# Retention and a routed mixture of experts on one core: masks built from a triangle, rows scaled by head, new token groups, and four subtractions on GpSimd

**Trace summary.** One profiled execution on the slowest core, in us unless ns is written; L12 is line 12 of the kernel. 1 busy time (PEld: TensorE's weight loads), 2 busy tenths in 40 slices (PEclk: granted clock), 3 DMA queues, 4 the chain that ended last, 5 costly groups with the idle time before them and its releaser, 6 DMA issues.

```text
span 273.9 us, 5270 instructions
## 1 busy us (share of the span) xinstructions
PE 252.9 (92%) x2119; PEld 218.8 (80%) x2119; DVE 177.7 (65%) x356; ACT 116.7 (43%) x179; POOL 69.6 (25%) x65
## 2 busy tenths in 40 slices
PE   8699988998797799999999999999999999999980
PEld 4588777887694698798799889889878988987960
DVE  0433878998868468557756846758763785684750
ACT  1022435444436364447426616444742562552720
POOL 0454148473257400150140122013012001001101
PEclk9799999999999999999999999999999999999997
DMA  7999999954993477673792683668378087362100
GB/s 224 389 346 351 317 413 374 356 176 143 365 378 115 136 304 268 228 276 113 271 345 64 280 283 149 252 231 277 123 276 323 19 306 271 142 227 117 30 2 25
DMA packets 13401, 63.57 MB, mean 232 GB/s; under 512 B 2671, under 2 KB 2799, under 8 KB 11328
## 3 DMA queue, kind: packets, MB, share of 16 engines
q1 hardware_dynamic: 10096, 56.28, 57.0%
q0 software_dynamic: 3280, 6.94, 6.9%
HBM read 56.27 MB, written 11.10 MB: 246 GB/s over the span
## 4 chain that ended last, share of the span: by engine, by line
PE 73%; DVE 8%; issue 7%; DMA 5%; ACT 3%; SPq 1%; POOL 1%; POOLq 0%; ACTq 0%
PE ps L1194 20%; PE ps L1197 10%; PE ps L1170 9%; PE ps L1171 9%; PE ps L1172 9%; DMA q_and_k_by_dim<-qkv 5%; PE ps L1039 3%; DVE w_split L814 3%; PE ps L1029 3%; PE ps L1127 2%; PE ps L1160 2%; PE ps L1079 2%; ACT w_split L572 1%; PE ps L1053 1%; PE ps L1066 1%
## 5 line engine op out<-in xcount | busy, mean ns | idle before, releaser
L814 DVE TENSOR_TENSOR w_split<-w_raw,w_split 128x1024 fp32r<-128x1024 f32 x72 | 87.1, 1225 | 12.7 <-ACT w_split L588 8.3
L1194 PE MATMUL ps<-w_split,hT_parts 128*128 128x512 f32 (+1 forms) x256 | 83.9, 399 | 2.1 <-ACT hT_parts L616 2.0
L588 ACT CAST w_split<-w_raw 128x1024 fp32r<-128x1024 f32 x64 | 65.0, 1047 | 0.5 <-DMA w_raw<-w 0.5
L1170 PE MATMUL ps<-xT_parts,w_split 128*128 128x240 f32 x224 | 61.7, 276 | 1.7 <-issue 1.7
L1171 PE MATMUL ps<-xT_parts,w_split 128*128 128x240 f32 x224 | 61.3, 274 | 0.0
L1172 PE MATMUL ps<-xT_parts,w_split 128*128 128x240 f32 x224 | 61.3, 274 | 0.0
L1194 PEld LDWEIGHTS ps<-w_split,hT_parts 128*128 128x128 f32 (+1 forms) x256 | 46.5, 182 | 16.1 <-ACT hT_parts L616 4.0
L509 POOL DMA_INDIRECT out<-y_rows,scatter_idx x16 | 17.7, 1105 | 150.0 <-DVE y_rows L857 150.0
L1197 PE MATMUL ps<-w_split,hT_parts 128*128 128x512 f32 (+1 forms) x128 | 50.3, 393 | 0.0
L1170 PEld LDWEIGHTS ps<-xT_parts,w_split 128*128 128x128 f32 x224 | 42.3, 189 | 2.1 <-issue 1.9
L616 ACT ACTIVATE hT_parts<-ps 128x480 fp32r<-128x480 f32 x28 | 16.0, 572 | 62.9 <-PE ps L1172 62.9
(11 more groups left out here) (124 smaller groups left out, 294.6 us busy)
## 6 DMA issues: line engine op xcount, KB each, us to landing
w_raw<-w SPq DMA_DIRECT2D x16, 2048.0 KB, 8.7
q_and_k_by_dim<-qkv SPq DMA_DIRECT2D x12, 512.0 KB, 7.5
k_and_v_by_token<-qkv SPq DMA_DIRECT2D x12, 512.0 KB, 6.4
w_raw<-w SPq DMA_DIRECT2D x8, 512.0 KB, 8.4
x_rows_sorted<-x_sorted SPq DMA_DIRECT2D x9, 257.0 KB, 2.9
x_rows_sorted<-x_sorted SPq DMA_DIRECT2D x7, 224.9 KB
x_sorted<-ident_router SPq DMA_DIRECT2D x2, 257.0 KB, 6.7
c_attn_sb<-c_attn SPq DMA_DIRECT2D x1, 512.0 KB, 5.6
```

The lines of the kernel that those rows point to most:

```text
L588: nc.scalar.copy(ws[:, u % 2, 0, half, cols], raw[:, half, cols]).then_inc(w_hi[half], 1)
L814: V.tensor_tensor(ws[:, u % 2, 1, half, cols], raw[:, half, cols], ws[:, u % 2, 0, half, cols].bitcast(fp32), ALU.subtract).then_inc(w_lo[ ...
L1170: MM(to, ws[:, par, 0, 0, cols], xT[:, i, 0, 0:w], start=(i == 0), stop=False)
L1194: last = MM(to, hs, ws[:, par, 0, 1, cols], start=(part == 0 and f == 0), stop=(part == 1 and f == KF - 1))
```

**Old kernel.**

- median time: 276.42 us
- lowest, highest of 3: 275.29, 277.63 us
- profiled execution: own time: 275.93 us
- its span: 273.9 us
- granted TensorE clock, mean: 0.987
- PE busy: 252.9 us (92%)
- DVE busy: 177.7 us (65%)
- ACT busy: 116.7 us (43%)
- POOL busy: 69.6 us (25%)
- bytes read, written: 56.27 MB, 11.10 MB

**Task.**

```python
# retention, per head h: gamma = 1 - 2 ** (-5 - h)
state = gamma * state + outer(k[t], v[t])
x[t]  = (q[t] @ state) / sqrt(64)
# mixture of experts on x (tokens x 512)
logits = x @ w_gate                       # 8 columns
fresh_e = argmax(logits)
e = fresh_e if s == 0 or sigmoid(x @ w_local) < 0.5 else prev_e
out[s] = softmax(logits)[e] * (relu(x @ w1[e]) @ w2[e])
```

**Modification.**

1. The mask of 512 KB is no longer loaded. A triangle of 128 x 128 is, with a factor for each head and source position, and VectorE multiplies them once. The factor that depends on the target position is applied later: GpSimd's product of queries and decays is gone, TensorE reads the queries as they were loaded, and ScalarE copies the rows out of PSUM in eight multiplications, one per head, where there was one copy. The logits are kept per head and scaled by VectorE before they are summed.
2. Constants are loaded from ScalarE's queue, the queries and keys have four buffers instead of three, and values and keys by token are asked for ahead of queries.
3. The groups are 3-3-3-2-1 chunks instead of 3-3-2-2-2, and steps of the routing stand elsewhere on VectorE and TensorE.
4. The low parts of the four pieces of expert 0's second weights are subtracted on GpSimd, in chunks 8 to 11.
5. In unit 0 the first split of the next weights stands one step later, and VectorE's table of region ends stands behind the four pairs of unit 0.

```diff
-XL = P + NE + 1
+XL = P + 2 * (NE + 1)
+Q_SLOTS = 4
+PARTS = 6
-GROUPS = [(0, 1, 2), (3, 4, 5), (6, 7), (8, 9), (10, 11)]
+GROUPS = [(0, 1, 2), (3, 4, 5), (6, 7, 8), (9, 10), (11,)]
-SCATTERS = {6: (0, 1), 7: (2,), 9: (3, 4), 10: (5,), 11: (6, 7)}
+SCATTERS = {6: (0, 1), 7: (2,), 9: (3, 4), 10: (5,)}
...
# SyncE: loads
             load_qk(0)
-            sp.dma_start(ca[:, 0:MASK], c_attn[:, 0:MASK]).then_inc(mask_in, 16)
             load_kv(0)
-            sp.dma_start(ca[:, MASK:], c_attn[:, MASK:]).then_inc(dec_in, 16)
             load_qk(1)
             load_kv(1)
-            sp.dma_start(idw[:, :, :], ident_router.rearrange("p (n e) -> p n e", n=HP)).then_inc(idw_in, 16)
             load_qk(2)
             load_kv(2)
-            sp.dma_start(cr[:, :], c_route[:, :]).then_inc(cr_in, 16)
+            load_qk(3)
             for m in range(SLOTS, NX):
-                sp.wait_ge(sc_done, m - SLOTS + 1)
-                if later(m - SLOTS) > later(m - SLOTS - 1):
-                    sp.wait_ge(q_ready, later(m - SLOTS))
-                load_qk(m)
+                sp.wait_ge(y_done, m - SLOTS + 1)
+                load_kv(m)
+                if m + 1 < NX:
+                    load_qk(m + 1)
                 i = m - SLOTS
                 if i < 2 * PIECES:
                     load_piece(i // PIECES, i % PIECES)
-                sp.wait_ge(y_done, m - SLOTS + 1)
-                load_kv(m)
...
# GpSimd
-                nc.gpsimd.tensor_tensor(qd[:, m % 2, :, :], io_q[:, m % SLOTS, 0, :, :], q_dec,
-                                        ALU.mult).then_inc(q_ready, 1)
+            def split_low(i):
+                cols = slice(i * PIECE, (i + 1) * PIECE)
+                pool.wait_ge(w_hi[1], i + 1)
+                nc.gpsimd.tensor_tensor(ws[:, 0, 1, 1, cols], raw[:, 1, cols], ws[:, 0, 0, 1, cols].bitcast(fp32),
+                                        ALU.subtract).then_inc(w_lo[1], 1)
             for m in range(NX):
                 if m + 1 < NX:
-                    q_decayed(m + 1)
                     k_decayed(m + 1)
+                if m >= 8:
+                    split_low(m - 8)
                 if m in SCATTERS:
                     scatter_rows(SCATTERS[m])
...
# ScalarE
-                if m >= 4:
-                    act.wait_ge(less_ready, GROUP_OF[m - 4] + 1)
+                if m >= PARTS:
+                    act.wait_ge(less_ready, GROUP_OF[m - PARTS] + 1)
-                nc.scalar.copy(x_row(m)[:, 0:DM].rearrange("p (a m w) -> p a m w", a=2, m=2),
-                               xl_ps[:, :, :, 0:P]).then_inc(xr_ready, 1)
+                for h in range(H):
+                    n, r = h // 2, h % 2
+                    last = nc.scalar.mul(x_row(m)[:, h * D:(h + 1) * D], xl_ps[:, n // 2, n % 2, r * D:(r + 1) * D],
+                                         x_dec[:, h:h + 1])
+                last.then_inc(xr_ready, 1)
...
+            act.dma_start(ca[:, :], c_attn[:, :]).then_inc(dec_in, 16)
+            act.dma_start(idw[:, :, :], ident_router.rearrange("p (n e) -> p n e", n=HP)).then_inc(idw_in, 16)
+            act.dma_start(cr[:, :], c_route[:, :]).then_inc(cr_in, 16)
+            act.wait_ge(dec_in, 16)
...
-            for i in range(PAIRS):
+            low_parts(0, 0)
+            relu(0, 0)
+            for i in range(1, PAIRS):
+                split_hi(1, 0, i - 1)
                 low_parts(0, i)
-                split_hi(1, 0, i)
                 relu(0, i)
+            split_hi(1, 0, PIECES - 1)
...
# VectorE
+            for r in range(2):
+                V.tensor_tensor(mask[:, r, :, :], causal.unsqueeze(1).to_broadcast([P, HP, P]),
+                                s_decay[:, r, :].unsqueeze(2).to_broadcast([P, HP, P]), ALU.mult).then_inc(mask_ready, 1)
...
+                a = k.did(V.tensor_tensor(lgs[:, 0:n, :, :], lgp[:, at:at + n, :, :],
+                                          x_dec.unsqueeze(1).unsqueeze(3).to_broadcast([P, n, H, NE + 1]), ALU.mult))
+                k.wait(a)
+                a = k.did(V.tensor_reduce(lg[:, 0:n, :], lgs[:, 0:n, :, :].rearrange("p g h e -> p g e h"),
+                                          AX.X, ALU.add))
...
             for m in range(NX):
                 if m + 1 < NX:
                     masks(m + 1)
                 if m == 1:
                     route_setup()
-                if m >= 4:
+                for g, ms in enumerate(GROUPS):
+                    if ms[-1] + 4 == m:
+                        route_e(g)
+                if 4 <= m < 8:
                     split_lo(0, (m - 4) // PIECES, (m - 4) % PIECES)
                 if m + 1 < NX:
                     state(m + 1)
...
                     if ms[-1] + 3 == m:
                         route_c(g)
-                        route_d(g)
-                        route_e(g)
                 for g, ms in enumerate(GROUPS):
                     if ms[-1] + 1 == m:
                         route_a(g)
-            route_c(3)
-            route_d(3)
+                for g, ms in enumerate(GROUPS):
+                    if ms[-1] + 3 == m:
+                        route_d(g)
+            route_e(2)
+            sums(3)
+            route_b(3)
             x_lo(0, 0)
             read_columns(0, 0)
+            route_c(3)
             route_a(4)
+            route_d(3)
             route_e(3)
             sums(4)
             route_b(4)
             route_c(4)
             route_d(4)
             route_e(4)
+            for i in range(PAIRS):
+                h_adds(0, i)
+                if i:
+                    split_lo(1, 0, i - 1)
+                h_low(0, i)
+            split_lo(1, 0, PIECES - 1)
             dve.wait_ge(tot_done, 1)
...
             V.tensor_tensor(sidx[0][0][:, :], sidx[0][0][:, :], pad[:, 0, 0:1], ALU.bitwise_or)
-            for i in range(PAIRS):
-                h_adds(0, i)
-                split_lo(1, 0, i)
-                h_low(0, i)
             y_rows(0, 0)
...
# TensorE
-                pe.wait_ge(q_ready, later(m))
...
-                        MM(y_ps[m % 2][rows, n, :], st[rows, n, :], qd[rows, m % 2, n, :],
+                        MM(y_ps[m % 2][rows, n, :], st[rows, n, :], io_q[rows, m % Q_SLOTS, 0, n, :],
...
+                for g, ms in enumerate(GROUPS):
+                    if ms[-1] + 4 == m:
+                        rank(g)
                 if m:
                     rows_and_logits(m - 1)
...
-                for g, ms in enumerate(GROUPS):
-                    if ms[-1] + 3 == m:
-                        rank(g)
-
+            rank(2)
             x_transpose(0, 0)
+            code_rows(3)
+            rows_and_logits(NX - 1)
             expert_col(3)
-            rows_and_logits(NX - 1)
+            up(0, range(0, 1))
             rank(3)
-            up(0, range(0, 2))
+            up(0, range(1, 2))
             code_rows(4)
             up(0, range(2, 4))
             expert_col(4)
```

More of the change, by code:

```diff
@@ L144, in bass_retention_moe_kernel @@
         early_x = ExitStack()
-        x0 = sb("x_rows_early", [P, EARLY_X + 2, XW], where=early_x)
+        x0 = sb("x_rows_early", [P, EARLY_X + 3, XW], where=early_x)
         early_x.close()
         hT = sb("hT_parts", [P, KF, 2, 2 * P], fp32r)
+        y_sb = [None, sb("y_rows1", [P, DM])]
         ov_x = sb("over_tokens", [NR, 1])
@@ L171, in bass_retention_moe_kernel @@
         h_sum = sb("h_sum", [P, 2, 2, P])
-        y_sb = [sb(f"y_rows{j}", [P, DM]) for j in range(2)]
+        y_sb[0] = sb("y_rows0", [P, DM])
         even_place = ExitStack()
@@ L188, in bass_retention_moe_kernel @@
         ws = sb("w_split", [P, 2, 2, 2, WHALF], fp32r)
[L190 to L193, removed]
+        causal = ca[:, 0:P]
+        o = P
+        s_decay = ca[:, o:o + H].rearrange("p (r n) -> p r n", r=2)
+        o += H
+        x_dec = ca[:, o:o + H]
+        o += H
         k_dec = ca[:, o:o + NC * H].rearrange("p (c h) -> p c h", c=NC)
@@ L270, in bass_retention_moe_kernel @@
         init = sem("route_init")
-        qk_in = [sem(f"qk_in{s}") for s in range(SLOTS)]
+        qk_in = [sem(f"qk_in{s}") for s in range(Q_SLOTS)]
         kv_in = [sem(f"kv_in{s}") for s in range(SLOTS)]
@@ L495, in _ @@
                 if m + 1 < NX:
-                    q_decayed(m + 1)
                     k_decayed(m + 1)
+                if m >= 8:
+                    split_low(m - 8)
                 if m in SCATTERS:
                     scatter_rows(SCATTERS[m])
-            scatter_rows((8, 9))
-            scatter_rows((10, 11))
+            for g in range(2, len(GROUPS)):
+                scatter_rows(GROUPS[g])
             pad_rows(2)
@@ L623, in _ @@
                 for g, ms in enumerate(GROUPS):
-                    if ms[-1] + 2 == m:
+                    if ms[-1] + 2 == m and g < 3:
                         exps(g)
@@ L627, in _ @@
                 x_copy(m)
+            exps(3)
+            keep_row(3)
             x_hi(0, 0)
@@ L712, in route_a @@
                 n = len(ms)
[L713 removed]
```

(18 more changed lines are left out.)

56 lines of the change are left out of this document (22 added, 34 removed).

**Forecast.** TensorE was taken as the bound from unit 1 on, so the time follows unit 1's start. The terms 4 - 1.5 - 1.5 + 2.2 = 3.2 us of gain gave 273.2 us, with a range of 269.5 to 277.5 us.

**Outcome.** Slower: a run takes 2.3% more time than it did.

The changed kernel takes 282.75 us, the median of 4 executions (280.36 to 284.09), against 275.86 us before (275.02 to 277.63). The ratio is 1.0231, with a 95% interval of 1.014 to 1.0323. It is slower, and the interval leaves open whether by more than 2%; 273.2 us had been forecast.

The account below looks back on a forecast made before the run.

Parts of the forecast that it names:

- That unit 1's start carries the whole change: From unit 1 on TensorE is the bound and unchanged, so the time moves by as much as unit 1 starts earlier.
- The waits for queries and one-hot codes, 4 us: TensorE in the chunks: most of 3.1 us for queries and keys, two thirds of 2.9 us for codes, removed: 4 us.
- ScalarE's multiplications: ScalarE in the chunks: eight multiplications take some 1.5 us where the copy took 0.59; 1.5 us lost in chunks 4 to 7.
- The scatter, 1.5 us: GpSimd in chunk 10: one subtraction of 2.9 us stands before the scatter of chunk 5, giving back 1.5 us.
- That 5 us off VectorE buy slack: Chunks 8 to 11: VectorE gives four subtractions of 1.24 us to GpSimd, 5 us, which mostly buys slack.
- its sentence on the other side: GpSimd's subtractions slow VectorE's routing while the late scatter holds TensorE: 5 us lost, 279.5 us; slower by over 1%: 0.16.
- The front of `down`, 2.2 us: Unit 0: the table of region ends (1.1 us) and last subtraction (1.13 us) leave the path before `down`: 2.2 us gained.

Follow-up runs that it names:

- the changed kernel with everything repaired: Changed kernel with subtractions on VectorE, high part before the row multiplications, filling matmuls, low-half copy before ScalarE's split in unit 0's pairs: 276.81 us, ratio 1.0050.
- the same kernel: Changed kernel with subtractions on VectorE and the high part ahead of the row multiplications, without filling matmuls: 276.57, 279.32, 280.59 and 280.95 us.

**Why the prediction was wrong.**

The main cause of the 6.9 us is the move of the four subtractions to GpSimd, together with the eight row multiplications that make their input late. GpSimd takes its queue in order, so it waits 5.2 and 1.7 us for the weights' high part, which ScalarE makes, subtracts for 2.35 us each time, and scatters the rows of chunk 5 at 69.05 us instead of 62.37. The transpose of unit 0 waits 4.0 us for these rows, and all behind it is 5.7 us late. With only the scatters put ahead of the subtractions it took 4.3 us less (280.13 against 284.42 us; in both, filling matmuls, whose results nobody reads, kept TensorE's clock up in its waits). The subtractions alone, put on the kernel before, cost 6.6 us (ratio 1.0239, 1.0192 to 1.0287).

A second cause lies ahead of the first subtraction. The scaling of the logits, new on VectorE, met GpSimd's product of keys and took 1.92 us instead of 0.37, TensorE waited 2.3 us for the code row behind it, and the lead of 1.85 us at chunk 8 was gone at chunk 9. With one copy in place of the eight multiplications this step took 0.37 us, and chunk 9 kept its distance of before. The forecast had no term for it.

The forecast was 273.2 us, from a gain of 4 us in waits of TensorE, losses of 1.5 us on ScalarE and 1.5 us at the scatter, and a gain of 2.2 us in front of unit 0's `down`. Point by point:

- **That unit 1's start carries the whole change** held: 5.7 us of 6.1 us of span.
- **The waits for queries and one-hot codes, 4 us**, were sized right: 3.1 + 2.9 us became 1.3 + 0.5 us, 4.2 us less. The reason was half wrong. The loads alone (fourth buffer, new order) left the wait for queries at 3.1 us and gave 0.44% (0.10 to 0.77%). So the fall comes with the rest of the change; that it is the mask which is no longer loaded was not tried by itself. And the gain did not last, as said above.
- **ScalarE's multiplications** take 1.75 us, estimated at 1.5 us. Their price was mis-sized: 1.5 us in chunks 4 to 7 was taken as an end of it. They stand ahead of the high part in every chunk, and with one copy instead (which leaves a factor out of the rows) the changed kernel took 279.12 us, 3.6 us less; at a clock of 0.987 to 0.989 that was 276.1 to 276.7 us, where the changed kernel took 280.36 us at 0.988. Behind the high part, with the subtractions on VectorE, they cost 1.2 us (278.05 against 276.84 us).
- **The scatter, 1.5 us**, is the step that failed. One subtraction was counted, at 2.9 us (it takes 2.35 us). What counts is the whole queue: two waits for ScalarE, then three subtractions and two scatters, which made the scatter 6.7 us late. With the scatters ahead in that queue unit 1 started 4.1 us earlier, with the filling and without, where 1.5 us had been counted.
- **That 5 us off VectorE buy slack** overlooked that GpSimd's instruction stops VectorE's. The time for which VectorE's small steps stood grew from 4.2 to 8.2 us. The forecast had this only in its sentence on the other side, where it and the late scatter were thought to cost 5 us and give 279.5 us. That was the mechanism; it was given too small a chance, and it was still 3 us short.
- **The front of `down`, 2.2 us**, gave 0.8 us in the trace and 0.55% (0.16 to 0.95%), 1.5 us, when it was put alone on the kernel before. The table of region ends did leave the path, but a pair grew from 1.80 to 2.12 us, since ScalarE's split now stood between its relu and the copy that VectorE needs next. With copy and split exchanged a pair is at 1.80 us again.

The two halves of the cause hide each other, so that undoing one shows little. In five kernels with filling matmuls (the changed kernel among them, clocks of 0.98 and more but for the one that is marked):

| | multiplications first | high part first |
|---|---|---|
| subtractions on GpSimd, ahead of the scatters (the change) | 284.42 us | not run |
| subtractions on GpSimd, behind the scatters | 280.13 us | 282.99 us (0.974 to 0.990) |
| subtractions on VectorE | 282.26 us | 278.05 us |

From the kernel with the scatters ahead (280.13 us), moving the subtractions to VectorE loses 2.1 us, and making the high part first loses 2.9 us, or 0.5 us in its one execution at a clock of 0.990 (280.59 us); doing both gains 2.1 us. With late high parts VectorE's subtractions come late too (282.26 against 278.05 us). With early ones GpSimd's fall on VectorE's routing, where two steps of 3 and 24 columns stood for 3.0 us each.

The granted clock is a cost of some of these kernels and not the main cause of the changed one. The changed kernel with the clock held by filling took 284.42 us, no less than without, and its transpose of unit 0 still waited 3.1 us for its rows and started as late, at 75.06 us. How much of the 6.9 us the clock has is open: filling costs time of its own, the changed kernel's one execution at 0.988 was 2.4 us under its median, and in its trace a stretch of half clock made it 6.2 us from chunk 9 to chunk 10, where full clock made it 5.0 us with the scatters first. With the subtractions back on VectorE it is 4.5 us: 286.72 us with the clock at 1.2 GHz from 75 to nearly 96 us, 282.26 us with it held.

What remains open: the last 1.5 us between the changed kernel with everything repaired (276.81 us) and its before (275.30 us). The multiplications' 1.2 us and the filling's own time are in it, but no run took both away with the clock held; nor was the new grouping of 3-3-3-2-1 chunks tried by itself. Against a kernel before with two of these repairs, the high part first and the order in the pairs of unit 0, the gap is larger, as that one took 273.61 us.

**What to carry to other kernels.**

Work moved to an idle engine goes into a queue: list what stands ahead of each urgent item there, waits included, and put the urgent item first. GpSimd and VectorE are not independent: a long elementwise instruction on GpSimd can stop even a VectorE step of three columns till its end, so it should not run beside a chain of such steps (280.59 us with the four subtractions on GpSimd and 277.6 to 279.0 us with them on VectorE, at clocks of 0.990 to 0.993 and the high part first in both). When undoing one part of a change brings nothing or makes it worse, undo it in pairs, with the clock held, before dropping the suspicion.

**What the runs showed of the hardware that was not expected.**

- A wait of 2.1 us in a stretch where TensorE had already been gappy was followed by 1.2 GHz for nearly 20 us, although the windows behind the wait show TensorE busy all through them (4.00 of 4.00 us). It depends on the execution: the same kernel took 276.57 us with a mean clock of 0.984 and 280.95 us with 0.955. Filling matmuls in the waits kept ten executions of it between 277.62 and 279.13 us.
- In the traces of the changed kernel and of the high part first, VectorE's stopped steps end within 0.05 us of GpSimd's instruction (the scaling of 216 columns 0.25 us behind it), and not only with long ones: two products of 1.29 and 1.05 us back to back stopped a step of 3 columns for 2.35 us. Which step is hit changes with shifts of a microsecond: in chunk 7 it was 0.8 us in the kernel before and 2.2 us with the loads alone.
- Not every step is stopped. Over all twenty traces, from 8 to 100 us, 382 of VectorE's operations began inside one of GpSimd's elementwise ones, at least 0.05 us behind its start and 0.3 us ahead of its end. All 41 tensor_tensor with both inputs in SBUF and all 37 tensor_scalar ran over their usual time by more than 0.1 us; none of the 304 others did, which were reductions, scans and copies, and tensor_tensor with an input in PSUM.
- The reverse is there too: in the changed kernel GpSimd's issue of a scatter took 1.86 us instead of 1.0 us beside one of VectorE's subtractions of 1024 columns.
